# Mixing three key tiles in every third slot of the attention stage, with VectorE's share of the copies moved to those slots

## The edit

The mix of a half is done in two groups of three key tiles, in slots 1 and 4 of the six (so 1, 4, 7 and 10 of a step), in place of three groups of two tiles in slots 0, 2 and 4. VectorE copies the second halves in these slots, and ScalarE in all others, so that ScalarE makes 20 of the 24 copies of a step in place of 18. The waits ahead of the first group of each half move with it.

```diff
                 t = s % NT
-                return [t, t + 1] if t % 2 == 0 else []
+                return {1: [0, 1, 2], 4: [3, 4, 5]}.get(t, [])
 
             def turned_by_act(s, half):
-                return half == 0 or s % 2 == 1
+                return half == 0 or s % 3 != 1
...
-                    if s == 0:
+                    if s == 1:
                         pe.wait_ge(v_loaded[pp], n_v[pp](p - 1, 0, i))
 
                         pe.wait_ge(probT_act, n_turn_by[True](p - 1, (SLOTS - 1, 0), i))
                         pe.wait_ge(probT_dve, n_turn_by[False](p - 1, (SLOTS - 2, 1), i))
                         pe.wait_ge(x_stored, n_x.after(p - 1, i))
-                    if s == NT:
-                        pe.wait_ge(probT_act, n_turn_by[True](p, (1, 1), i))
-                        pe.wait_ge(probT_dve, n_turn_by[False](p, (0, 1), i))
+                    if s == NT + 1:
+                        pe.wait_ge(probT_act, n_turn_by[True](p, (1, 0), i))
+                        pe.wait_ge(probT_dve, n_turn_by[False](p, (1, 1), i))
```

## What the kernel has to compute

```python
def _attn_ref(q, k, v, proj):          # q, k, v: (2, 8, 768, 64), proj: (64, 6)
    q_bits = (np.einsum('bhsd,dk->bhsk', q, proj) > 0).astype(np.int64)
    k_bits = (np.einsum('bhsd,dk->bhsk', k, proj) > 0).astype(np.int64)
    powers = 2 ** np.arange(n_bits)
    mask = np.sum(q_bits * powers, -1)[:, :, :, None] == np.sum(k_bits * powers, -1)[:, :, None, :]
    scores = np.where(mask, scale * np.matmul(q, k.transpose(0, 1, 3, 2)), -1000000000.0)
    scores = scores - np.max(scores, axis=-1, keepdims=True)
    attn = np.exp(scores)
    attn = attn / (np.sum(attn, axis=-1, keepdims=True) + 1e-09)
    return np.matmul(attn, v)

def reference(...):
    x = _attn_ref(q, k, v, proj)       # then rearranged to (2, 768, 512)
    x = _moe_ref(x, ...)
    return _moe2_ref(x, ...)
```

## Baseline

| | |
|---|---|
| time, median of 3 runs | 597.84 us (595.13 to 2980.82) |
| time of the profiled execution | 597.65 us |
| span of the profile | 595.9 us |
| busy share of the span: PE, DVE, ACT, POOL | 92%, 65%, 55%, 12% |
| mean granted clock of TensorE | 0.985 |
| scores, exponentials (ACT, L551) | 96 of 994 ns |
| minimum of a score tile (DVE, L632) | 96 of 957 ns |
| copy of a transposed half on ACT (L565) | 144 of 479 ns |
| PE idle from 45 to 220 us (steps with scores and mix) | 0.00 us |

### Profiler output for the unedited kernel

The page is one execution under the profiler, slowest core; times in us unless marked ns, Lnnn a source line. Parts: engine busy times, 40 slices in busy tenths (PEclk is TensorE's granted clock), DMA queues, the critical chain, the costliest instruction groups (busy, mean ns, idle before and its releaser), DMA issues. The chain is left out here.

```text
span 595.9 us, 9690 instructions
## 1 busy us (share of the span) xinstructions
PE 548.3 (92%) x3280; PEld 434.5 (73%) x3280; DVE 390.0 (65%) x781; ACT 329.9 (55%) x705; POOL 72.8 (12%) x85
## 2 busy tenths in 40 slices
PE   1899999999999999898989999967798979999997
PEld 0766777767767676596769988556677968978986
DVE  2787777777777775625453456457877994794482
ACT  2788788888788887526764646425642440440420
POOL 2010000000000000000321010102074430310000
PEclk9999999999999999899999999997999989999999
DMA  6564545353534360223222112002430000000001
GB/s 173 141 156 117 144 111 142 93 157 78 157 98 137 104 220 2 72 53 69 65 66 51 36 37 54 1 2 61 124 98 24 32 0 35 19 2 35 19 0 53
DMA packets 25634, 45.17 MB, mean 76 GB/s; under 512 B 4096, under 2 KB 11776, under 8 KB 25472
## 3 DMA queue, kind: packets, MB, share of 16 engines
q1 hardware_dynamic: 25280, 43.94, 27.3%
q10 hardware_dynamic: 320, 0.79, 0.5%
HBM read 17.97 MB, written 4.72 MB: 38 GB/s over the span
## 5 line engine op out<-in xcount | busy, mean ns | idle before, releaser
L632 DVE TENSOR_REDUCE smin<-score 128x1 f32<-128x768 f32 x96 | 91.9, 957 | 43.0 <-PE score L476 38.6
L551 ACT ACTIVATE prob<-score,sbias,ssc 128x768 f32<-128x768 f32 x96 | 95.4, 994 | 12.4 <-DVE sbias L635 9.4
L565 ACT COPY probT<-turned 128x384 f32<-128x384 f32 x144 | 63.9, 479 | 37.5 <-PE turned L488 37.4
L475 PE MATMUL score<-khh,qhl 128*128 128x384 f32 x192 | 75.5, 393 | 7.3 <-DMA klm<-bit_rows 4.3
L488 PE MATMUL turned<-ident,prob 128*128 128x128 f32 x576 | 79.2, 274 | 0.7 <-ACT probT L565 0.7
L488 PEld LDWEIGHTS turned<-ident,prob 128*128 128x128 f32 x576 | 69.1, 142 | 5.2 <-issue 1.8
L508 PE MATMUL mixed<-probT,v_nat 128*64 128x384 f32 x360 | 67.8, 498 | 0.0
L476 PE MATMUL score<-klm,qm 128*128 128x384 f32 x192 | 66.1, 344 | 0.0
L475 PEld LDWEIGHTS score<-khh,qhl 128*128 128x128 f32 x192 | 37.1, 193 | 34.6 <-issue 30.1
L1413 PE MATMUL score<-m_h,wk_h 128*128 128x384 f32 x128 | 45.3, 354 | 8.8 <-DVE m_l L1531 4.8
L1413 PE MATMUL score<-m_l,wk_h 128*128 128x384 f32 x128 | 44.3, 346 | 0.0
(11 more groups left out here) (154 smaller groups left out, 1157.5 us busy)
## 6 DMA issues: line engine op xcount, KB each, us to landing
khh<-qhl SPq DMA_DIRECT2D x30, 192.0 KB, 3.2
qk<-in_qT_dram SPq DMA_DIRECT2D x16, 192.0 KB, 3.3
klm<-lo SPq DMA_DIRECT2D x16, 192.0 KB, 3.4
qhl<-lo SPq DMA_DIRECT2D x16, 192.0 KB
v_nat<-in_v_dram SPq DMA_DIRECT2D x8, 384.0 KB, 3.1
out_dram<-res SPq DMA_DIRECT2D x12, 256.0 KB, 2.0
qk<-in_kT_dram SPq DMA_DIRECT2D x15, 192.0 KB, 3.3
qm<-qhl SPq DMA_DIRECT2D x15, 192.0 KB, 3.4
```

Source lines behind the costliest of these rows:

```text
L475: pe.matmul(o, qhl[h][:, w], khh[h][:, cols(n)], start=True, stop=False)
L551: act.activation(prob[s % 2][:, :, :], score[s % 2][:, :, 0:HALF], ACT.Exp, bias=sbias[:, s % 2, :], scale=ssc[:, s % 2, :], accum_out=ssu ...
L565: act.copy(*turned_copy(p, s, half)).then_inc(probT_act, 1)
L632: dve.tensor_reduce(smin[:, b, :], score[b][:, :, 0:HALF], AX.XY, ALU.min).then_inc(min_ready, 1)
```

## Measured

New time over old: 1.0153, so slower.

The changed kernel took 603.88 us (median of 4 runs, 603.24 to 605.81): 1.0153 times the time before, with a 95% interval of 1.0118 to 1.0188. That is slower by about 9 us, and within 2%. The ratio, which goes by fast runs alone, isn't that of the two medians of four: the kernel before has 597.44 us there, with one run of 2980.82 among the four, which would make 1.011. In the 19 runs of it that stand beside the experiments its median is 595.01 us, 8.9 less than 603.88, and the means (604.20 and 595.08) make 1.0153. The profiled execution has a span of 601.8 us.

A forecast was written before the change was run, and what follows sets the result against it. The prediction took TensorE to bound steps 1 to 7; 10 us lost in these seven steps, 1 us more in step 0 and 0.5 less in step 8, added to 597.8, gave 608.5 us, likely between 602 and 612.5.

The forecast's parts named there:

- The switches saved: TensorE, steps with mix: four groups of three in place of six of two save two switches, 0.6 us a step.
- Scores wait for the exponentials two slots back: Consecutive slots without mix: TensorE waits on ScalarE's exponentials, 0.6 us in slots 8, 9 and 0.3 in slots 2, 3.
- Slots 1 and 7: Transposes after the split and two ScalarE copies get the second copy 0.55 us late, twice a step.
- A step's sum: Each of steps 1 to 7: 2.0 us lost and 0.6 saved, 1.45 longer; 10 us in seven steps.
- Step 0: First step, without mix and bound by ScalarE: gains two copies, 1 us longer.
- Step 8: Last step of the first stage: loses two switches, 0.5 us shorter.
- The total: Whole kernel: 608.5 us; within 2% 0.58, slower by over 2% 0.38, faster by over 2% 0.04.
- The strongest way to the other side: Copies and exponentials run earlier behind the longer mix, closing the wait; only switches count: 593.3 us, not slower.

## Review

### Why the prediction was right in its sum, and which of its terms were wrong

The prediction was 608.5 us, about 10.7 slower than the time before; measured were 603.88, about 9 slower and within 2%. The main cause of the slower time is the grouping of the mix (TensorE's weighing of the values): slots without mix now follow each other, and waits for ScalarE that a mix used to cover are bare, 1.93 us of them in each step of 12 slots. With the new grouping and the old share of the copies the kernel took 1.019 times the time before (1.0144 to 1.0235), as slow as the whole change within the intervals (1.0153, 1.0118 to 1.0188). A step with scores and mix went from 28.05 to 29.40 us with the change and to 29.44 with the grouping alone. Of the prediction's terms those for the steps with scores and mix held in size, one of them for a wrong reason; those for the first and the last step had the wrong sign, and that their errors go opposite ways is luck. The new share of the copies alone, with the old grouping, took 1.007 times the time before (1.0045 to 1.0095): TensorE then waits in slots 2 and 8 for VectorE's copy, which the new grouping puts into slots with a mix, so that this cost isn't in the change's time.

- **The switches saved, 0.6 us a step.** The prediction counted 0.3 us for each change of TensorE into a group of the mix and out of it. Right. A slot with a group of three takes 3.64 us where it waits for nothing, 2.26 more than a slot without mix; the prediction's figures were 1.61 + 0.65 = 2.26. Two fewer groups a step give 0.58, which is what the 1.93 us of waits leave to the 1.35 that a step grew.
- **Scores wait for the exponentials two slots back: 0.6 us in slots 8 and 9, 0.3 in slots 2 and 3.** Right, in mechanism and size. The prediction read 3.38 us for two bare slots off the step that has no mix, against 2.76 of TensorE's own work; the changed kernel shows 3.39 in slots 8 and 9, and 3.40 in slots 2 and 3, where the spread of the denominators covers part (0.63 and 0.30 lost). That the chain through the minimum sets it was shown by shortening that chain alone: with a minimum over half the scores, 0.40 us shorter, the pair of slots shrank by 0.39 (3.46 to 3.07) with ScalarE's work unchanged.
- **Slots 1 and 7, 0.55 us each.** Right in size (0.50), wrong in reason, and so by luck. The transposes of these slots wait for ScalarE's copies of slots 0 and 6, which stand behind ScalarE's split of the next head's operands. The prediction blamed the second copy there, which the change takes from VectorE. With that copy given back to VectorE, 0.43 of the wait stayed. With both copies left to ScalarE and the split moved behind them, all of it went (4.14 to 3.64 us a slot). It is the split, ahead of even the first copy, that TensorE waits for; before, a mix in slots 0 and 6 covered it.
- **A step's sum, 1.45 us longer.** Measured: 1.35. Seven steps gave 9.65 us, to the start of the last score slot, where 10.2 were predicted.
- **Step 0, one more microsecond for two more copies.** Wrong in sign. With the new share of copies alone, and first matmuls as slow as before, it ended at 37.4 us, 0.2 earlier than before, so the copies cost nothing there. In the changed kernel it ended 1.35 us earlier, for a reason that isn't the change's as far as the runs show: the first matmuls came 0.32 us apart until about 16.6 us, and in the kernel before until about 21.5.
- **Step 8, half a microsecond saved.** Wrong in sign: 15.79 us became 17.22 from the last score slot to the second stage. With no mix in slot 0, TensorE waits 1.05 us there for ScalarE's copies, and with none in slot 8 it waits 0.57 for the spread's copy between slots 8 and 9. The prediction counted the switches of this step and not what the mix had covered. This was read from the trace and not isolated by a run.
- **The total.** The sum was 10.7 us; the first stage lost 9.7 in the trace (0.2 before step 0, -1.5 in it, 9.65 in the seven steps and 1.4 in step 8), and the timed runs give 8.9 to 9.1. The predicted time lies 4.6 us above the measured median: 1.8 by the sum, and 2.8 because it was added to 597.8, where the 19 runs of the kernel before that stand beside the experiments have a median of 595.01. The 9.7 hold the 1.35 us of the shorter slow stretch in step 0. With the grouping alone, where that stretch was as long as before, the second stage began 11.4 us later than before. So the change costs nearer to 11 us in the first stage, as far as two executions show it.

The strongest way to the other side was that copies and exponentials would run early enough behind the longer mix to close the wait. They don't: the scores of the first bare slot come only behind the mix, and the chain starts with them.

On the Trainium skill's page "Perfetto Trace Analysis", section "Matmuls", matmul groups should rotate through PSUM banks so that their evacuation overlaps the next group's matmuls. The kernel does that with two buffers of scores, and the trace shows how far it goes here: it covers the chain only while TensorE has about 3.4 us of work (3.38 to 3.48 in the rows) between the scores of a slot and those two slots on, and two bare slots have 2.76.

### What to carry to other kernels

Work that has no deadline of its own, such as the mix here, also pays by where it stands: it covers the waits of the loop beside it. Before making fewer and larger groups of it, take the length of the loop without it (a stage or step that lacks it shows it in the same trace) and compare that with what each stretch between groups would hold. Saving two switches of 0.29 us cost 1.93 us of waits a step.

Read such losses from start to start; the idle time in the rows showed little more than half.

### What the runs showed of the hardware that was not expected

The same code behind the first stage took 344.2 to 348.4 us in six executions, so one pair of profiles can hide 4 us of a 9 us loss. Most of the 3.8 us between the executions before and after lie where the first was granted a lower clock, 3.0 in three stretches. One of these stands behind an idle time that is the same in both. The first products of the second stage, before and after the change, each behind 2.89 us of idle time:

```profile
247.50 0.66 PE L948 MATMUL side<-x_h,wqk_h 128*128 128x384 f32 x1 [2.89 <-DVE x_l L1183]
247.96 0.53 PE L948 MATMUL side<-x_h,wqk_l 128*128 128x384 f32 x1
248.28 0.53 PE L948 MATMUL side<-x_l,wqk_h 128*128 128x384 f32 x1
```

```profile
257.23 0.42 PE L948 MATMUL side<-x_h,wqk_h 128*128 128x384 f32 x1 [2.89 <-DVE x_l L1183]
257.48 0.34 PE L948 MATMUL side<-x_h,wqk_l 128*128 128x384 f32 x1
257.66 0.33 PE L948 MATMUL side<-x_l,wqk_h 128*128 128x384 f32 x1
```

In the first they come 0.32 us apart until 250.5, in the second 0.17 to 0.18 from the second to the third of each group of three; the mean granted clock from 247 to 264 us is 0.90 in the first, and 1.00 from 257 to 273 in the second, so the first had a stretch at the lower level of 1.2 GHz and the second none, after the same idle time. It cost only 0.35 us by the next long wait (265.3 and 274.7 us), since at the higher level TensorE waits between these groups (the next ones begin at 258.00, 258.87 and 259.74); the larger parts, 1.12 and 1.56 us, come later, from 403 and from 431 us. What made the granted clock differ between executions of the same code stays open. In step 0 matmuls 0.32 us apart stand beside a granted clock of 1.00 in the rows; there the pace of the matmuls was the better witness.

The Trainium skill's page "TensorE: Matmul & The Clock Gate", section "Wait — 56ns, not 53.3ns?", gives the distance of matmuls at 1.2 GHz as the columns over the clock; for 384 columns that is 0.32 us, an estimate with which the rows agree.
